# Attention products with v: 129 columns for every tile instead of 65

### What does this kernel compute?

```python
scores = scale * np.matmul(q, k.transpose(0, 1, 3, 2))
kth = np.partition(scores, -top_k, axis=-1)[..., -top_k:-top_k + 1]   # top_k = 32
scores = np.where(scores >= kth, scores, -1000000000.0)
attn = np.exp(scores - np.max(scores, axis=-1, keepdims=True))
attn = attn / (np.sum(attn, axis=-1, keepdims=True) + 1e-09)
return np.matmul(attn, v)
```

### What does the change do?

In `values`, the two bounds `lo` and `hi` go. For every tile the five products now stream all 129 columns of `v_sb` and write all 129 columns of the output tile. The number of instructions, the weight loads, the waits and the copies out are the same; `save_out` still reads only the 65 columns of its head. The added columns of a full tile (the product with the other head's v) are never read.

```diff
                 at_least(pe, out_saved, t - 1)
-                par, j = divmod(s, NT)
-                lo, hi = (0, VW) if j == 2 * FULL else (j // FULL * DH, j // FULL * DH + DH + 1)
+                par = s // NT
                 for c in range(KC):
                     k = P if c < FULL else TAIL
-                    last = pe.matmul(out_ps[s % 2][:, lo:hi], prob_t[0:k, s % 2, c, :], v_sb[par][0:k, c, lo:hi],
+                    last = pe.matmul(out_ps[s % 2], prob_t[0:k, s % 2, c, :], v_sb[par][0:k, c, :],
                                      start=(c == 0), stop=(c == KC - 1))
                 last.then_inc(summed, 1)
```

### Where does the old version spend its time?

How to read it: one execution, slowest core, us unless ns; L and a number is a source line. 1 busy time by engine, 2 the same in 40 slices (tenths; PEclk the granted TensorE clock), 3 DMA queues, 4 the chain that set the end, 5 groups by cost and what they waited for, 6 DMA issues and landing times. The chain is left out here.

```text
span 1265.1 us, 25656 instructions
## 1 busy us (share of the span) xinstructions
PE 1150.6 (91%) x6763; PEld 1032.9 (82%) x6763; DVE 808.1 (64%) x3417; ACT 587.7 (46%) x1474; POOL 600.8 (47%) x571
## 2 busy tenths in 40 slices
PE   6999999999989999998887478999999999999995
PEld 5999999888888889888774368898898898898883
DVE  6667666899898797989967834452543533523523
ACT  5665566777776776777752122121221212322211
POOL 5666666788888787888854410101101011251101
PEclk9999999988776686778967769999999999999997
DMA  2010010010110010100007220000000000220000
GB/s 80 2 31 21 10 31 13 18 30 30 30 30 20 10 30 30 30 20 19 2 1 280 70 102 18 18 18 33 9 24 26 16 25 17 83 83 26 17 18 7
DMA packets 38189, 43.47 MB, mean 34 GB/s; under 512 B 24785, under 2 KB 24785, under 8 KB 38098
## 3 DMA queue, kind: packets, MB, share of 16 engines
q1 hardware_dynamic: 34738, 32.06, 8.1%
q0 software_dynamic: 3360, 10.49, 2.4%
HBM read 70.84 MB, written 9.96 MB: 64 GB/s over the span
## 5 line engine op out<-in xcount | busy, mean ns | idle before, releaser
L284 POOL TENSOR_TENSOR rests<-score,work 128x576 f32<-128x576 f32 x144 | 232.9, 1617 | 151.3 <-DVE work L537 151.3
L604 PE MATMUL bank<-v_sb,prob_t 128*128 128x65 f32 (+3 forms) x1440 | 283.5, 352 | 0.0
L604 PEld LDWEIGHTS bank<-v_sb,prob_t 128*128 128x128 f32 (+1 forms) x1440 | 265.8, 266 | 18.6 <-issue 3.4
L481 DVE MAX8 cand<-score 128x8 f32<-128x72 f32 x1152 | 215.4, 217 | 5.8 <-ACT score L353 5.5
L297 POOL TENSOR_TENSOR prob<-prob,rests 128x576 f32<-128x576 f32 x144 | 203.0, 1410 | 0.7 <-DVE rests L541 0.7
L593 PE MATMUL bank<-ident,prob 128*128 128x128 f32 x576 | 129.3, 364 | 40.0 <-POOL prob L297 39.5
L593 PEld LDWEIGHTS bank<-ident,prob 128*128 128x128 f32 x576 | 84.0, 181 | 73.6 <-POOL prob L297 55.2
L353 ACT ACTIVATE score<-bank 128x576 f32<-128x576 f32 x144 | 93.0, 647 | 99.4 <-PE bank L584 98.8
L584 PE MATMUL bank<-k_hi,q_hi 64*128 64x288 f32 (+1 forms) x288 | 125.8, 438 | 7.7 <-DVE k_lo L556 6.5
L381 ACT ACTIVATE prob_t<-bank 128x512 f32<-128x512 f32 x144 | 85.9, 597 | 86.1 <-PE bank L594 85.6
L367 ACT ACTIVATE prob<-score,neg_max 128x576 f32<-128x576 f32 x144 | 110.4, 767 | 0.1
(11 more groups left out here) (189 smaller groups left out, 2705.3 us busy)
## 6 DMA issues: line engine op xcount, KB each, us to landing
raw<-w SPq DMA_DIRECT2D x22, 2048.0 KB
q_raw<-q_t SPq DMA_DIRECT2D x16, 320.0 KB, 2.9
k_raw<-k_t SPq DMA_DIRECT2D x16, 288.0 KB, 2.7
v_sb<-v SPq DMA_DIRECT2D x32, 128.0 KB, 2.3
x_rows<-x_n SPq DMA_DIRECT2D x16, 256.0 KB
win_sb<-w_in SPq DMA_DIRECT2D x1, 2048.0 KB, 7.9
wout_sb<-w_out SPq DMA_DIRECT2D x1, 2048.0 KB, 13.8
v_sb<-v SPq DMA_DIRECT2D x32, 16.0 KB, 2.1
```

The source lines that it names most:

```text
L284: pool.tensor_tensor(rests[:, s % 2, :], score[:, s % SB, :], work[:, b, :], ALU.mult).then_inc(rested, 1)
L481: ins = dve.max(cand[:, s % 2, 8 * c:8 * c + 8], score[:, s % SB, c * CW:(c + 1) * CW])
L604: last = pe.matmul(out_ps[s % 2][:, lo:hi], prob_t[0:k, s % 2, c, :], v_sb[par][0:k, c, lo:hi], start=(c == 0), stop=(c == KC - 1))
```

### How fast was the old version?

| | |
|---|---|
| median of 3 runs | 1280.28 us (1277.09 to 1282.48) |
| span of the profiled execution | 1265.1 us |
| stage A in it | about 0 to 655 us |
| stages B and C in it | about 655 to 1265 us |
| busy share of the span | PE 91%, PEld 82%, DVE 64%, ACT 46%, POOL 47% |

### What happened to the run time?

Faster: a run takes 6.7% less time than it did.

The changed kernel takes 1193.3 us (median of 4 runs, 1191.8 to 1195.4) against 1281.4 us (1277.1 to 1299.7) for the kernel before: a ratio of 0.933, with a 95% interval of 0.929 to 0.937. The profiled execution has a span of 1193.4 us and belongs to the run of 1195.4 us.

The account below looks back on a forecast made before the run. Stage A was taken as bound by PE at the low clock, then DVE: 19.7 + 487.6 + 1 + 34.0 + 28.9 = 571.2 us, 81.6 less; 1280.3 - 81.6 = 1198.7, say 1199 us, range 1188 to 1245.

Parts of the forecast that it names:

- What bounds: Stage A: PE bounds at 1.2 GHz, 5.22 us a tile; with PE at 2.4 GHz DVE does, 3.87 us.
- What raises the clock: Stage A: PE's clock follows streamed columns or rows in use, not busy time; rise expected by about 35 us.
- Cost at the low level: Stage A's low-clock steps: 64 more columns cost 0.12 us a step, 6.4 us over 53 full-tile steps.
- Cost at the high level: Stage A's high-clock steps: at most 0.15 us more, covered by PE's 0.81 us wait; taken as nothing.
- No fall, or one that the next step mends: Stage A at the high level: with 10 x 64 more columns a step, the clock stays up or recovers within a step.
- stretches of 0.50 between two tail tiles: Clock line of the profile after: if such low-clock stretches are still seen, the prediction is wrong.
- The end of stage A: Stage A's last L541 comes at 571.2 us, against 652.8 us before: 81.6 us less.
- 14 pairs of 34.8 us: Stage A, pairs at DVE's pace of 9 x 3.87 us each: 487.6 us in all.
- From the span to the median: Whole kernel: median taken as 15.2 us above the profiled span, so 1183.5 us of span becomes 1198.7 us.
- Part of the low stretches stays: Rival, stage A: some low-clock stretches remain, 1251 us (first 37 tiles) or 1242 us (half the steps); chance 0.16.
- The columns only cost: Rival, stage A: all low stretches stay and full-tile steps get 0.12 us longer, 1287 us; chance 0.06.
- nothing: Rival: added columns run wholly beside the weight loads and the clock does not react, 1280 us; chance 0.03.

Follow-up runs that it names:

- c81: Kernel before, with 81 instead of 65 columns in the products of every full tile with v: 1218.0 us, ratio 0.970.
- c97: Kernel before, with 97 instead of 65 columns in the products of every full tile with v: 1207.9 us, ratio 0.959.
- x128: Kernel before, 65 columns kept, plus one unread fp32 product (128 rows by 256 columns of v) in each full tile: 1205.6 us, ratio 0.956.
- x0: Kernel before plus one unread fp32 product of 128 rows by 256 columns in each full tile, streaming zeros instead of v: 1201.5 us, ratio 0.960.
- t65: Kernel before, with the tail tiles' products with v cut from 129 to 65 columns (outputs not the reference's): 1359.8 us, ratio 1.085.
- x32: Kernel before plus one unread fp32 product of 32 rows by 256 columns in each full tile: 1269.9 us, ratio 1.012.
- bloop6: Kernel before, with stage A's loop over pairs written with six pairs a round instead of two (one jump back instead of five): 1247.1 us.
- loop12: Changed kernel, with all 16 pairs of stage A written out, no loop over pairs on every engine but SP: 1178.5 us.

### Why was the prediction right, and where it was off?

It said 1199 us, with 1188 to 1245; it came to 1193.3 us. Point by point:

- *What bounds.* Right. With the clock up, DVE is the bound at the pace read from the earlier trace rows: 3.87 us a tile, 34.8 us a pair by the sum, 34.8 to 35.2 us in the pairs of the changed kernel without a jump (36.0 us in the one with the longest fall).
- *What raises the clock.* This was chosen, not read, and c81, c97, x128, x0 and t65 bear it out: added work in the array raises it, and taking the tail's away leaves it down. That the measure is columns by rows is not shown (x32). The four tail tiles that failed before 220 us are no stretch with another rule: up to 70 us bloop6 runs the same instructions as the kernel before, and of the first tail tile's products, at 70.4 us in the one and 70.5 us in the other, only bloop6's are followed by a rise, at 71.9 us. The stretch behind it, first in the kernel before, then in bloop6 (the column of the clock isn't on record for the first; its pace, 45 matmuls against 64, is the low one):

```profile
75.00:85.00 10.00, 10.00 (x45) 9.29 (x45) 7.04 (x39) 5.72 (x16) 6.58 (x6) 1.00 0.30 79
```

```profile
75.00:85.00 10.00, 8.30 (x64) 7.39 (x63) 9.73 (x49) 7.93 (x22) 8.24 (x8) 1.00 0.29 80
```

What decides whether such a tile succeeds isn't shown.
- *Cost at the low level.* 0.12 us a step was right in kind (5.11 with 81 columns, 5.13 with 97, 5.20 with 129, from 5.08), and there are hardly any low steps left to pay it.
- *Cost at the high level.* Taken as nothing, and it is: the steps without a jump are mostly 3.82 to 3.89 us with 65 and with 129 columns, and the cover is still 0.76 us.
- *No fall, or one that the next step mends.* Right in the main. Stage A has eleven falls before its last 3 us: nine are over within a step, one at 454 us lasts 6.8 us, and one at 379 us 10.2 us; this stretch of 3 us has one of the nine:

```profile
165.00:168.00 3.00, 3.00 (x17) 2.77 (x17) 3.00 (x20) 2.44 (x8) 3.00 (x3) 0.57 0.00 0
```

DVE is busy all 3.00 us of it. In the longest one it isn't (steps of 4.46 and 4.13 us at about 385 us):

```profile
380.00:389.00 9.00, 8.72 (x40) 7.92 (x41) 8.17 (x44) 5.43 (x15) 7.55 (x8) 0.50 0.23 52
```

The prediction had named stretches of 0.50 between two tail tiles as a sign that it is wrong. By the letter they are there; they are short, and cost next to nothing.
- *The end of stage A.* This is the step that failed in size: 571.2 us forecast, 582.9 measured. The term "14 pairs of 34.8 us" left out the five jumps back, steps of 5.84 to 6.06 us instead of 3.87, 10.4 us in all. The trace of before has them, in the list of waits from 30 to 570 us:

```profile
DVE top L509 <- issue: 11.3, 5, 2.6
```

They were put down to the clock instead. The 79.7 us that the prediction named as the cost of the low level are all that the 143 steps take over 3.87 us, and the five jump steps of before (5.85 to 6.28 us) hold 10.5 us of it. The 69.2 us that remain are what the change brought in stage A (69.9). loop12, which has no jump, ends stage A at 568.7 us, within 3 us of the 571.2.
- *From the span to the median.* Wrong, and it made up for the miss. I took 15.2 us as lying around the span. In every run for which both are listed the time is only 1.7 to 2.0 us above the span of that same run. The profiled execution of before was a quick one: about 1267 us, 14 us below the median. So of the 88.1 us, 69.9 are in stage A of the two traces, 1.8 behind it, and the other 16 are the distance of the two profiled executions from their medians (14.3 and 2.1). With 1.9 us in place of 15.2 the forecast would have been 1185 us. That 1199 lies within 6 us of the measured time is in part luck: a gain in stage A that was 12 us too large, and 13 us too many added on top.
- *The rivals.* "Part of the low stretches stays" happened here only as the short falls; c81 and c97 are that case. "The columns only cost" and "nothing" are out.

Between the two profiled traces the account closes. Why the single runs of before differ as they do isn't shown. In the 22 runs of it in the three groups, the eight above 1285 us have a mean clock of 0.785 to 0.834, and the quickest of each group (1250.7, 1241.9 and 1218.6 us) 0.850, 0.846 and 0.873. But these means count what lies ahead of the first record of the clock as full, as in the earlier trace rows: of t65's four runs, 1354.0 to 1364.3 us, three have 0.720 to 0.729 and one 0.881. They are no more than a hint.

The rule that the prediction cites from the Trainium skill ("TensorE: Matmul & The Clock Gate", section "Why this matters for your kernels": keep the engine busy without gaps and the clock is full) does not hold for this kernel: t65 is busy 200.00 of 200 us by the profile, at 0.50.

### What carries over to other kernels?

When PE is busy all the time and slow, look at its clock before its work: where, as here, 64 more columns in ten products cost 0.12 us of a 5 us step, wider operands can hold the clock up, and even a product of zeros into unused PSUM columns did. Ask it of every stretch, as one tile in nine decided it here. And before a new bound is summed up, list the waits that low and high stretches share (here the jumps back): they are what is left, and writing the loop out was worth another 15 us (1193.4 to 1178.5 us, on another chip), the fastest version of this study. And take the time and the span from the same execution before adding one to the other.

### What I had not expected of the hardware

- The spread. The kernel before ran anywhere from 1218.6 to 1321.1 us in 26 runs, the changed kernel from 1191.7 to 1200.4 us in 9. A kernel whose clock rises and falls as this one's is not only slow but irregular, and a ratio from a few runs of it is less sure than its interval says: for the same pair of kernels, 0.933 (0.929 to 0.937) in the first group and 0.954 (0.937 to 0.971) in the second.
- 16 more columns, a quarter of the change, brought 45 of some 69 us (c81, by medians against the 1262.6 us of its group and 1193.4 us of the changed kernel in the second group).
- What the added product multiplies makes no difference to be seen: x0, with zeros, 1201.5 us (1197.7 to 1216.0), x128, with v, 1205.6 us (1196.8 to 1210.0), on two chips.
- A jump back costs DVE 2.2 us at each round, and in the changed kernel the clock falls 2 to 5 us behind each.
